# A fused attention and MLP kernel: low parts of the first x in halves, another order of the first MLP step, and zero matmuls at the start

**Trace summary.** One profiled execution on the slowest core, in us unless ns is written; L12 is line 12 of the kernel. 1 busy time (PEld: TensorE's weight loads), 2 busy tenths in 40 slices (PEclk: granted clock), 3 DMA queues, 4 the chain that ended last, 5 costly groups with the idle time before them and its releaser, 6 DMA issues.

```text
span 871.9 us, 16148 instructions
## 1 busy us (share of the span) xinstructions
PE 851.2 (98%) x5840; PEld 768.0 (88%) x5840; DVE 652.0 (75%) x1452; ACT 524.6 (60%) x1145; POOL 79.2 (9%) x174
## 2 busy tenths in 40 slices
PE   6999899999999999999999999999999999999997
PEld 4888788999999999999999988989888888898886
DVE  6999878876768667687676787677877777767664
ACT  7999434333244333253433787877787777867774
POOL 6678600000000000000000000000000000000000
PEclk9999999999999999999999999999999999999999
DMA  6776706557487697688688555555575555665522
GB/s 224 228 252 185 268 13 241 198 177 265 145 298 293 248 321 279 227 295 293 231 301 283 174 186 192 194 184 180 184 260 184 162 188 192 218 227 171 194 73 73
DMA packets 72046, 185.34 MB, mean 213 GB/s; under 512 B 7200, under 2 KB 19488, under 8 KB 69920
## 3 DMA queue, kind: packets, MB, share of 16 engines
q1 hardware_dynamic: 71104, 183.23, 61.5%
q10 hardware_dynamic: 864, 1.08, 0.3%
HBM read 141.82 MB, written 42.47 MB: 211 GB/s over the span
## 4 chain that ended last, share of the span: by engine, by line
PE 86%; DVE 8%; issue 2%; ACT 1%; DMA 1%; POOL 1%; DVEq 0%
PE psum L682 37%; PE psum L716 21%; PE psum L721 13%; PE psum L723 7%; PE psum L620 3%; PE psum L532 2%; PE psum L578 2%; DVE hidden_sum L1195 1%; DVE probs L1070 1%; DMA wout_raw<-w_out 1%; DVE g_lo L1249 1%; DVE x_lo L1119 1%; POOL probs L506 1%; DVE xt_raw L1114 1%; DVE kept L1174 0%
## 5 line engine op out<-in xcount | busy, mean ns | idle before, releaser
L682 PE MATMUL psum<-xt_hi,comb 128*128 128x384 f32 x1344 | 398.4, 338 | 4.1 <-DVE hidden_sum L1195 3.9
L682 PEld LDWEIGHTS psum<-xt_hi,comb 128*128 128x128 f32 x1344 | 247.9, 188 | 21.9 <-issue 8.1
L716 PE MATMUL psum<-wout,g_hi 128*128 128x512 f32 x576 | 180.2, 394 | 0.3 <-DVE g_lo L1249 0.3
L721 PE MATMUL psum<-g_hi,wout 128*128 128x512 f32 x384 | 149.8, 393 | 1.3 <-DVE g_lo L1249 1.3
L1249 DVE TENSOR_TENSOR g_lo<-work,g_hi 128x384 fp32r<-128x384 f32 x192 | 102.6, 553 | 60.8 <-ACT g_hi L906 59.3
L906 ACT ACTIVATE g_hi<-work 128x384 fp32r<-128x384 f32 x192 | 96.9, 516 | 75.8 <-DVE work L1236 40.0
L682 PE MATMUL psum<-x_lo,comb 128*128 128x384 f32 x384 | 129.4, 337 | 0.0
L716 PEld LDWEIGHTS psum<-wout,g_hi 128*128 128x128 f32 x576 | 106.0, 188 | 12.4 <-issue 0.7
L716 PE MATMUL psum<-wout,g_lo 128*128 128x512 f32 x288 | 113.9, 395 | 0.0
L723 PE MATMUL psum<-g_hi,wout 128*128 128x256 f32 x384 | 107.9, 281 | 0.0
L682 PE MATMUL psum<-xt_lo,comb 128*128 128x384 f32 x288 | 96.9, 336 | 0.0
(11 more groups left out here) (93 smaller groups left out, 1282.3 us busy)
## 6 DMA issues: line engine op xcount, KB each, us to landing
comb<-comb SPq DMA_DIRECT2D x80, 768.0 KB, 4.9
wout<-wout SPq DMA_DIRECT2D x48, 512.0 KB, 4.8
comb<-comb SPq DMA_DIRECT2D x8, 1792.0 KB, 7.1
comb<-kept SPq DMA_DIRECT2D x8, 1792.0 KB, 6.9
wout_raw<-w_out SPq DMA_DIRECT2D x48, 256.0 KB, 6.0
comb<-comb SPq DMA_DIRECT2D x40, 256.0 KB, 3.1
v_raw<-v SPq DMA_DIRECT2D x16, 512.0 KB, 3.5
raw<-w_in SPq DMA_DIRECT2D x32, 256.0 KB, 7.1
```

The source lines that it names most:

```text
L682: last = pe.matmul(psum[:, H_BANK + i % 2, 0:NH], wi, mi[:, k, :], start=first, stop=True, skip_group_check=True)
L716: last = pe.matmul(psum[:, Y_BANK + c, :], g[:, r, tok], w, start=start and m == 0, stop=True, skip_group_check=True)
L721: pe.matmul(psum[:, Y_BANK + c, :], wi[:, w], g[:, r, 0:512], start=start and m == 0, stop=True, skip_group_check=True)
```

**Old kernel.**

| | before |
|---|---|
| median time of 3 runs | 874.05 us (873.89 to 875.11) |
| profiled execution, its own time | 873.73 us |
| its span in the profile | 871.9 us |
| TensorE matmul busy | 851.2 us, 98% |
| VectorE busy | 652.0 us, 75% |
| ScalarE busy | 524.6 us, 60% |
| GpSimd busy | 79.2 us, 9% |
| chain that ended last, by engine | PE 86%; DVE 8%; issue 2% |

**Reference program.**

```python
scores = scale * q @ k.T                       # per batch and head
mask = (rel >= 0) & (rel < 128)                # causal, window of 128
scores = where(mask, scores + alibi_bias, -1e9)
attn = exp(scores - max); attn = attn / (sum + 1e-9)
x = (attn @ v) laid out as 2304 tokens x 512
h = maximum(x @ w_in, 0);  x = (h * h) @ w_out          # first MLP
h = x @ w_in2;             return (h * cos(h)) @ w_out2  # second MLP
```

**Change tried.** Four things are changed. GpSimd makes the low parts of B11 and T3 alone, in two halves each, in turns 12 to 15, and VectorE makes those of T4 and B22 as well. In the last pairs and in the first MLP step the order of work on TensorE, ScalarE and VectorE is another: product 5 of step 0 comes ahead of the last `values`, the first piece of second product 1 ahead of step 1, and a difference for the next slab (`moving_sum(1, "T3")`) moves into step 1. In attention the sums of a pair are inverted at another place of the next pair's biases (after two of them in turn 1, after five else), and in turn 2 the first transposes come ahead of the other scores. VectorE clears `part_a` first of all, and TensorE multiplies it by itself twice (256 columns) before the first scores.

```diff
@@ -50,12 +50,13 @@
 
 
 FIRST = 256
+WARM = 2
 LATE_LOADS = 2
 FIRST_T = 11
 FIRST_HI = {11: "B11", 12: "T3", 13: "B21", 14: "T2", 15: "B22"}
-FIRST_LO = {13: ["B11"], 16: ["T3", "T4", "B22"]}
-FIRST_LO_POOL = ["B11", "T3", "T4", "B22"]
-FIRST_LO_DVE = ["T2", "B21", "T1"]
+FIRST_LO = {12: ("T3", 0), 13: ("B11", 0), 14: ("B11", 1), 15: ("T3", 1)}
+FIRST_LO_POOL = {"B11": 3, "T3": 4}
+FIRST_LO_DVE = ["T2", "B21", "T1", "T4", "B22"]
 FIRST_PAIRS = [8, 12, 16]
 
 
@@ -505,11 +507,11 @@
                     m = probs_of(p, u)
                     pool.tensor_scalar(m, m, inverse[:, r, u:u + 1], 1.0, ALU.mult, ALU.mult).then_inc(probs_ready, 1)
 
-            def first_moving_lo(name):
+            def first_moving_lo(name, k):
                 pool.wait_ge(t_done, T_READ[name])
                 pool.wait_ge(xt_hi_ready, HI_ORDER.index(name) + 1)
-                pool.tensor_tensor(moving_lo(0, name), moving_raw(0, name), moving_hi(0, name).bitcast(F32),
-                                   ALU.subtract).then_inc(first_lo_ready, 1)
+                pool.tensor_tensor(moving_lo(0, name)[:, k, :], moving_raw(0, name)[:, k, :],
+                                   moving_hi(0, name)[:, k, :].bitcast(F32), ALU.subtract).then_inc(first_lo_ready, 1)
 
             pool.wait_ge(distance_ready, 3)
             pool.wait_ge(upper_ready, 1)
@@ -518,8 +520,8 @@
                 bias_tables(d)
             for s in range(1, PAIRS + 1):
                 normalise(s - 1)
-                for name in FIRST_LO.get(s, ()):
-                    first_moving_lo(name)
+                if s in FIRST_LO:
+                    first_moving_lo(*FIRST_LO[s])
 
         @block.tensor
         def _(pe):
@@ -542,7 +544,13 @@
                                      start=True, stop=True)
                 return last
 
-            def all_scores(p):
+            def warm_up():
+
+                pe.wait_ge(warm_ready, 1)
+                for _ in range(WARM):
+                    pe.matmul(psum[:, O_BANK, 0:2 * P], part_a[:, 0:P], part_a[:, P:3 * P], start=True, stop=True)
+
+            def first_scores(p):
 
                 if p == 0:
                     pe.wait_ge(q_first, 16)
@@ -551,6 +559,9 @@
                     pe.wait_ge(qk_landed[p % QK_RING], 32 * (p // QK_RING + 1))
                     pe.wait_ge(biased, UNITS * (p - 1) + 2)
                 scores(p, 3).then_inc(scores_ready, 1)
+
+            def other_scores(p):
+
                 if p == 0:
                     pe.wait_ge(qk_landed[0], 32)
                 else:
@@ -657,7 +668,7 @@
                     pe.wait_ge(comb_landed[r][GROUP_FIRST[i]], 16 * ((n - MADE) // 2 + 1))
                 if n == 0:
                     if m in FIRST_LO_POOL:
-                        pe.wait_ge(first_lo_ready, FIRST_LO_POOL.index(m) + 1)
+                        pe.wait_ge(first_lo_ready, FIRST_LO_POOL[m])
                     else:
                         pe.wait_ge(xt_ready, FIRST_LO_DVE.index(m) + 1)
                 elif n % STEPS == 0:
@@ -733,7 +744,7 @@
 
                 old, new = second(n - 2), second(n - 1)
                 if n <= 2:
-                    return ((0, 1, 1, 1, 1, 1, 1), (1, 1, 0, 0, 1, 1, 2))[n - 1][i]
+                    return ((0, 1, 1, 1, 1, 0, 1), (1, 1, 0, 0, 1, 1, 2))[n - 1][i]
                 if n % STEPS == 1:
                     if i < 2:
                         return 3 if old else 2
@@ -742,24 +753,28 @@
 
             def mlp_step(n):
                 old = second_product(2 * n - 4) if n > 2 else zeroth
-                new = second_product(2 * n - 1)
+                new = second_product(2 * n - 1) if n > 1 else first
                 olds = 2 if n % STEPS == 1 and n > 1 else 4
                 for i in range(len(PRODUCTS)):
                     hidden_product(n, i)
                     for _ in range(pieces_after(n, i)):
                         if n == 1:
-                            next(new if i < 5 else old)
+                            next(new if i < 4 else old)
                         else:
                             next(old if i < olds else new)
 
-            zeroth = second_product(0)
-
+            zeroth, first = second_product(0), second_product(1)
+
+            warm_up()
             for s in range(PAIRS):
-                all_scores(s)
+                first_scores(s)
                 if s == 2:
                     pe.wait_ge(pool_consts, 2)
+                    transposes(0, 0)
+                other_scores(s)
+                if s > 2:
+                    transposes(s - 2, 0)
                 if s >= 2:
-                    transposes(s - 2, 0)
                     transposes(s - 2, 1)
                 if s >= 3:
                     values(s - 3)
@@ -782,10 +797,11 @@
             transposes(PAIRS - 1, 2)
             transposes(PAIRS - 1, 3)
             hidden_product(0, 4)
+            hidden_product(0, 5)
             values(PAIRS - 1)
-            hidden_product(0, 5)
             hidden_product(0, 6)
             pe.wait_ge(x_ready, PAIRS)
+            next(first)
             for n in range(1, ALL):
                 mlp_step(n)
             for q in (2 * ALL - 4, 2 * ALL - 1, FINAL):
@@ -859,8 +875,8 @@
                 act.activation(wout[:, r, 0, :], wout_raw[:, r, 1, :], ACT.Copy).then_inc(wout_hi_ready, 1)
 
             def round_moving(t, name):
-                if t == 0 and name in PLACE:
-                    act.wait_ge(x_ready, FIRST_PAIRS[0])
+                if t < SUPERS and name in PLACE:
+                    act.wait_ge(x_ready, FIRST_PAIRS[t])
                 else:
                     act.wait_ge(t_done, 4 * t + T_STEPS[name])
                 act.activation(moving_hi(t, name), moving_raw(t, name), ACT.Copy).then_inc(xt_hi_ready, 1)
@@ -929,7 +945,8 @@
                 t, j = divmod(n, STEPS)
                 job = job_of(n)
                 copy_part(n)
-                round_g(n - 1, 2)
+                if n > 1:
+                    round_g(n - 1, 2)
                 if job is not None and n % 2 == 0:
                     kept_weights_hi(job)
                 if j == 1 and t > 0:
@@ -1010,16 +1027,17 @@
                     exponent(s, u)
             copy_pt(PAIRS - 3, 2)
             round_moving(0, "T1")
+            round_moving(0, "T4")
             copy_part(0)
-            round_moving(0, "T4")
+            round_wout(1)
             copy_pt(PAIRS - 2, 0)
             copy_pt(PAIRS - 2, 2)
             copy_first_sum(0)
             round_g(0, 0)
             copy_pt(PAIRS - 1, 0)
             copy_pt(PAIRS - 1, 2)
-            round_wout(1)
             round_g(0, 1)
+            round_g(0, 2)
             for n in range(1, FRESH):
                 first_step(n)
             for n in range(FRESH, ALL + 1):
@@ -1032,6 +1050,7 @@
         def _(dve):
 
 
+            dve.memset(part_a[:], 0.0).then_inc(warm_ready, 1)
             dve.memset(consts[:, 0:1], math.pi / 2)
             dve.memset(consts[:, 1:2], ROUNDER)
             dve.memset(consts[:, 2:3], -ROUNDER)
@@ -1297,12 +1316,15 @@
                 copy_pt(PAIRS - 3, 3)
                 invert_sums(PAIRS - 1)
                 split_moving(0, "B21")
+                split_moving(0, "T1")
+                split_moving(0, "T4")
                 copy_x(PAIRS - 3)
                 copy_pt(PAIRS - 2, 1)
                 part_b_sum(0)
                 copy_pt(PAIRS - 2, 3)
-                split_moving(0, "T1")
+                split_moving(0, "B22")
                 make_g(0, 0)
+                split_wout(1)
                 copy_x(PAIRS - 2)
                 copy_pt(PAIRS - 1, 1)
                 part_c_sum(0)
@@ -1310,20 +1332,21 @@
                 lo_g(0, 0)
                 c22_sum(0)
                 make_g(0, 1)
-                copy_x(PAIRS - 1)
-                lo_g(0, 1)
                 c21_sum(0)
                 make_g(0, 2)
+                lo_g(0, 1)
+                lo_g(0, 2)
+                copy_x(PAIRS - 1)
                 c12_sum(0)
                 make_g(0, 3)
-                moving_sum(1, "T3")
-                split_wout(1)
 
             def first_step(n):
                 t, j = divmod(n, STEPS)
                 job, turn = job_of(n), j == 1
+                moving = T_AT[j if t > 0 else j - 1]
                 part_b_sum(n)
-                lo_g(n - 1, 2)
+                if n > 1:
+                    lo_g(n - 1, 2)
                 if turn and t > 0:
                     put_y(t - 1)
                 if makes_weights(n):
@@ -1338,8 +1361,8 @@
                 if makes_weights(n) and not turn:
                     weights_lo(n + 1)
                 make_g(n, 0)
-                if T_AT[j] and not turn:
-                    moving_sum(t + 1, T_AT[j])
+                if moving and not turn:
+                    moving_sum(t + 1, moving)
                 c22_sum(n)
                 make_g(n, 1)
                 if makes_weights(n):
@@ -1415,12 +1438,10 @@
             for s in range(PAIRS):
                 if s >= 3:
```

(9 more changed lines are left out.)

**Forecast.** The prediction took TensorE to bound the kernel, its matmuls busy for 851.2 of 871.9 us. It summed 874.05 - 5.5 (handover) - 0.7 (start) = 867.9 us, with a range of 865.5 to 870.7 us.

**Outcome.** The edit saved 0.69% of the run time.

The changed kernel takes 867.74 us, the median of 5 runs (867.34 to 869.80), where the kernel before takes 874.05 us in 5 runs (873.05 to 875.20). The ratio is 0.9931, with a 95% interval of 0.9915 to 0.9947: faster by 6.3 us. The profiled run took 868.67 us and its span is 866.6 us.

What follows compares the result with a forecast made beforehand.

Steps and rivals of the forecast that it cites:

- VectorE shut out by GpSimd: Handover to MLP: GpSimd's low parts hold VectorE's T1 to 5.65 us, delaying first g, ScalarE's copy and TensorE by 2.45 us.
- GpSimd is quiet there: Handover after the change: GpSimd does no work there, so VectorE's three low parts run alone.
- 2.45 + 0.76 + 1.28 + 1.7 us to win, 5.5 us of it expected: Handover: three TensorE waits plus the slow clock, 6.2 us in all, of which 5.5 us was expected back.
- The clock term: Handover: a granted clock of 0.83 over 10 us costs TensorE about 1.7 us more.
- TensorE always busy past 145 us: Rest of the kernel past 145 us: TensorE never idles, so the gain stays.
- The half microsecond to wait for the last x: MLP step 1: still has to wait about half a microsecond for the copy of the last x.
- 0.7 us at the start from the zero matmuls: Start: zero matmuls raise the clock before the scores, worth about 1.2 us, counted as 0.7 us since idle time may undo it.
- Half operations of GpSimd in four turns, up to 0.9 us of VectorE each, mostly in slack: Attention turns 12 to 15: GpSimd's half operations may block VectorE about 0.9 us each, mostly in slack.
- The rival: Half operations block VectorE without slack, TensorE waits at the handover, its clock falls: about 876 us; slower by over 0.2%: 0.03.

Runs made afterwards that it cites:

- The first filling: Kernel before, with 18 identity matmuls of 128 columns put into TensorE's 2.45 us wait at the handover, ahead of the transposes; 874.57 us, ratio 1.0004.

**Why the prediction was right.**

**The main cause.** Most of the 6.3 us that the kernel gained (874.05 to 867.74 us) came because VectorE was no longer shut out by GpSimd at the handover from attention to the MLP, and TensorE therefore no longer waited 2.45 us there, nor ran 1.5 us longer at a lowered clock behind that wait. With the low parts of x moved alone, and all order as before, the kernel took 869.6 us, 4.4 us of the 6.3. With the new order alone, and the low parts left where they were, it took 872.4 us, 1.6 us of the 6.3: the order took away two short waits, 0.76 and 1.28 us.

**VectorE shut out by GpSimd.** The prediction read a subtraction of 5.65 us on VectorE, beside GpSimd's subtractions in the same stretch, as a lockout, and said that it holds up the first g, behind it a copy on ScalarE, and so TensorE. That was right. In the kernel before, the subtraction ends at 102.6 us, the first g at 103.1, ScalarE's copy of the transposed probabilities at 104.14, and TensorE goes on at 104.28 us. With GpSimd's work elsewhere the same instruction, at the same place in VectorE's order, took 1.10 us. With the subtraction moved ahead of GpSimd's work and GpSimd left alone, the next VectorE instruction with all its inputs in SBUF took 4.86 us instead of 0.56. The Trainium skill, page "SBUF — State Buffer", section "SBUF: two separate sides", says that an instruction of VectorE with two inputs in SBUF and a GpSimd one that reads SBUF share a pair of ports, and that whichever starts first has it for its whole instruction. The traces agree that one engine holds the other up, in both directions, but not that the hold ends with one instruction. With GpSimd's work cut into six halves of about 1 us back to back, VectorE's subtraction still took 5.89 us, through five ends of such instructions, and that kernel took 874.93 us against 873.92 us for the kernel before, measured beside it. So halving alone does not help. The prediction's "GpSimd is quiet there" was not so: GpSimd went on normalising, back to back, and VectorE's subtractions got in between these instructions, in 0.9 to 1.1 us each, while GpSimd's nine took 5.11 us and not 4.22. Moving the subtractions off the handover was enough.

**2.45 + 0.76 + 1.28 + 1.7 us to win, 5.5 us of it expected.** All three waits went. The clock term, taken as 1.7 us from a granted clock of 0.83 over 10 us, measured 1.5 us: behind the wait six matmuls went from 1.92 to 1.05 us, 64 others from 2.78 to 2.16 us. That the wait lowered the clock was only argued in the prediction. It is shown by the kernel before with TensorE kept busy in that wait: the granted clock in the 6 us from 104 us on rose from 0.72 to 1.00, and the time did not fall, 874.57 us, because the filling ran 1.4 us too long. Between the first product of MLP step 0 and that of step 3, the changed kernel is 5.8 us shorter (52.9 to 47.1 us). The prediction calls TensorE always busy past 145 us; it has 2.2 us of waits past 170 us before and 2.3 us after, so the gain stayed all the same.

**The half microsecond to wait for the last x.** The prediction kept this back as a wait ahead of step 1. The step failed in its place, and that the size fits is luck. Step 1 started without a wait. Instead TensorE waited 0.65 us ahead of step 2, for a sum that VectorE makes late in step 1. This wait stands in the profile with the new order alone too, and not in that with the low parts alone, so the new order brought it. With one sum put ahead of one low part of g on VectorE this wait fell to 0.18 us.

**0.7 us at the start from the zero matmuls.** The prediction counted this for a clock raised before the scores. The term is not borne out. The 32 score matmuls behind the zero matmuls took 2.63 us, as before (2.62 us), and the kernel without the zero matmuls took 867.37 us against 867.74 us with them. They ended 0.72 us before the scores came. Four of them, which run up to the scores, made these take 1.42 us but delayed their start by 0.9 us, and the kernel took 867.19 us. What the other changes to the start are worth stays open: with the whole start as before and the handover changed the kernel took 869.1 us (867.63 to 869.24), 1.4 us more than the changed kernel, in intervals that overlap. So that the total of 867.9 us came within 0.2 us is in part luck: the handover gave 5.8 us where 5.5 was counted, the zero matmuls nothing where 0.7 was counted, and the last half microsecond of the 6.3 us is not placed by any run, while the kernel's five runs lie 2.5 us apart.

**Half operations of GpSimd in four turns, up to 0.9 us of VectorE each, mostly in slack.** They cost nothing, but not because of slack: no VectorE instruction beside the first three took longer. The biases there, which read PSUM, took 0.35 us as elsewhere. Beside the fourth a subtraction of VectorE took 1.09 us and not 0.97, and it was GpSimd's half that gave way, 1.70 us and not 1.00. TensorE's idle time from 50 to 90 us is 0.1 us in the changed kernel and was 0.3 us before. The rival, a new wait at the handover with a fallen clock, did not come.

**What to carry to other kernels.**

When two engines subtract or multiply from SBUF in the same stretch and one instruction takes several times its usual time, look at what GpSimd does beside it; move GpSimd's work on two tiles to a stretch where VectorE reads PSUM, and give VectorE the rest even though it makes its list longer. Cutting that work shorter at the same place did not help here (874.93 us against 873.92 us). Price a wait of TensorE of about 2 us with the clock behind it: here a wait of 2.45 us cost 1.5 us more. After a wait is removed or an order changed, read the next step's waits: an engine can now be late by its order alone. Here a swap of two instructions took a new wait of 0.65 us down to 0.18 us, though the time of the whole kernel did not show it (868.05 us against 867.74 us).

**What the runs showed that was not expected.**

- VectorE got no turn between back-to-back GpSimd subtractions of two tiles in SBUF: 5.89 us behind six instructions of about 1 us. Between back-to-back GpSimd instructions with one tile as input (`TENSOR_SCALAR`, 128x192) it did: 0.95 us for a subtraction of the same size.
- The granted clock fell behind waits of 2.1 to 2.2 us in some runs and not in others: it was 0.57 to 0.73 over 16 to 20 us in four profiles, behind waits of 2.10 to 2.17 us, and 1.00 in three, behind waits of 2.17 to 2.18 us. With the wait filled, five runs lay within 0.6 us; with four zero matmuls at the start and the wait open, five others lay within 0.65 us. What decides it stays open.
- The profiled run of the changed kernel had a granted clock of 0.95 from about 12 us to the end, and its big matmuls kept their pace (337 ns on average against 338 ns before). A turn of attention took 5.61 us against 5.55 us. Its time, 868.67 us, is 0.9 us above the median. Why the column read 0.95 stays open.
- 128x128 float32 matmuls of the identity by itself took 0.22 us each, with two records in the profile; transposes of the same size took 0.13 us with one. The first filling was planned at 0.13 us each, 2.3 us, and took 4.0 us.
